# Attention with two gated layers: V's sums over four tokens from GpSimd to VectorE, and the second pooling at place 8

**Profiler page.** The page is one execution under the profiler, slowest core; times in us unless marked ns, Lnnn a source line. Parts: engine busy times, 40 slices in busy tenths (PEclk is TensorE's granted clock), DMA queues, the critical chain, the costliest instruction groups (busy, mean ns, idle before and its releaser), DMA issues.

```text
span 907.8 us, 17669 instructions
## 1 busy us (share of the span) xinstructions
PE 873.0 (96%) x6621; PEld 585.7 (65%) x6621; DVE 504.5 (56%) x1215; ACT 469.0 (52%) x1299; POOL 104.2 (11%) x139
## 2 busy tenths in 40 slices
PE   6888799999999999999999999999999999999998
PEld 4566577877778777777788865455464554554553
DVE  5887677384585774854734747155174173371540
ACT  4787557567565564653744655164173261451540
POOL 5202323013041023320210000000000000000000
PEclk9999999999999999999999999999999999999999
DMA  9803321614302224010000400000000000000000
GB/s 262 299 24 100 98 96 31 212 52 123 120 28 76 60 69 126 27 29 15 1 2 1 186 1 1 24 13 1 35 0 12 23 0 22 13 0 23 13 1 35
DMA packets 26534, 51.09 MB, mean 56 GB/s; under 512 B 1952, under 2 KB 9312, under 8 KB 26464
## 3 DMA queue, kind: packets, MB, share of 16 engines
q1 hardware_dynamic: 26464, 50.16, 17.4%
HBM read 45.43 MB, written 4.72 MB: 55 GB/s over the span
## 4 chain that ended last, share of the span: by engine, by line
PE 84%; DVE 8%; ACT 4%; issue 2%; POOL 1%; DMA 0%; SPq 0%; DVEq 0%; ACTq 0%; POOLq 0%
PE psum L850 36%; PE psum L953 21%; PE psum L901 19%; PE psum L319 2%; PE psum L272 2%; PE psum L292 2%; DVE g_words L887 1%; PE psum L265 1%; ACT prob L384 1%; DVE region L676 1%; PE psum L311 1%; POOL prob L406 1%; DVE g_words L334 1%; DVE gs L877 1%; DVE stat L397 1%
## 5 line engine op out<-in xcount | busy, mean ns | idle before, releaser
L850 PE MATMUL psum<-xs_words,region 128*128 128x288 f16 (+1 forms) x2688 | 388.7, 303 | 10.7 <-DVE gs L877 9.7
L850 PEld LDWEIGHTS psum<-xs_words,region 128*128 128x128 f16 x2688 | 258.1, 98 | 130.9 <-DVE gs L877 12.4
L901 PE MATMUL psum<-g_words,region 128*128 128x288 f16 x1536 | 202.4, 287 | 1.4 <-DVE region L676 1.4
L953 PE MATMUL psum<-region,g_words 128*128 128x512 f16 x864 | 188.3, 379 | 0.0
L901 PEld LDWEIGHTS psum<-g_words,region 128*128 128x128 f16 x1536 | 147.7, 98 | 39.7 <-DVE region L676 1.6
L953 PEld LDWEIGHTS psum<-region,g_words 128*128 128x128 f16 x864 | 84.6, 98 | 100.1
L934 DVE TENSOR_SCALAR region<-region 128x384 f32<-128x384 f32 x96 | 34.5, 360 | 136.9 <-ACT region L925 136.9
L406 POOL TENSOR_TENSOR prob<-prob,stat 96x408 f32<-96x408 f32 (+1 forms) x80 | 65.6, 820 | 327.5 <-DVE stat L399 327.5
L925 ACT ACTIVATE region<-psum,x_scl 128x384 f32<-128x384 f32 x96 | 55.8, 581 | 62.1 <-PE psum L850 62.1
L384 ACT ACTIVATE prob<-g_words,stat 96x102 f32<-96x102 f32 x192 | 70.1, 371 | 5.8 <-DVE stat L361 5.8
L962 ACT ACTIVATE region<-psum,x_scl 128x512 f32<-128x512 f32 x18 | 12.3, 682 | 111.0 <-PE psum L953 111.0
(11 more groups left out here) (83 smaller groups left out, 738.3 us busy)
## 6 DMA issues: line engine op xcount, KB each, us to landing
x_all<-in_w_out SPq DMA_DIRECT2D x16, 512.0 KB, 8.1
x_all<-in_w_in SPq DMA_DIRECT2D x16, 512.0 KB, 5.8
region<-in_w_out SPq DMA_DIRECT2D x10, 512.0 KB, 7.6
region<-in_v_win SPq DMA_DIRECT2D x16, 306.0 KB
region<-in_k_t SPq DMA_DIRECT2D x8, 582.0 KB, 4.4
region<-in_q_t SPq DMA_DIRECT2D x16, 288.0 KB, 3.5
out<-region SPq DMA_DIRECT2D x18, 256.0 KB, 2.0
region<-in_w_in SPq DMA_DIRECT2D x8, 512.0 KB, 16.7
```

Of the source, the lines that this page charges most:

```text
L850: mm = pe.matmul(dst, w[:, a, f // FG, c, P * (f % FG):P * (f % FG) + P], xs[:, b, c, :], start=(c == 0 and (a, b) == (0, 0)), stop=(c == ...
L901: mm = pe.matmul(dst, w_out1_parts[:, a, d, f, :], g1[:, b, f, :], start=(f == 0 and (a, b) == (0, 0)), stop=(f == FC - 1 and (a, b) == PA ...
L953: mm = pe.matmul(dst, g2[:, b, f, P * o:P * o + P], w_out2_parts[:, a, f, :], start=(f == 0 and (a, b) == (0, 0)), stop=(f == FC - 1 and ( ...
```

**Timings so far.**

| what | value |
| --- | --- |
| median of three runs | 911.95 us (911.76 to 912.35) |
| the profiled execution, its span | 909.59 us, 907.8 us |
| busy TensorE, VectorE, ScalarE, GpSimd | 873.0, 504.5, 469.0, 104.2 us |
| granted TensorE clock, mean of the span | 0.998 |

**Computes.**

```
q_d = q.reshape(B, H, Sd, factor, D).mean(axis=3)
k_d = k.reshape(B, H, Sd, factor, D).mean(axis=3)
v_d = v.reshape(B, H, Sd, factor, D).mean(axis=3)
out_d = sm_attn(q_d, k_d, v_d)
out_up = np.repeat(out_d, factor, axis=2)
...
attn_out = out_up + out_local          # out_local: attention in a band of |i - j| < 4
...
h = x @ w_in;  x = (h * sigmoid(h)) @ w_out          # first layer
h = x @ w_in;  x = elu(h) @ w_out                    # second layer
```

**Modification.** For the first batch GpSimd sums V as before, with three additions per pair. For the others VectorE does one reduction per pair. Three of a batch's four pairs are summed in the output phase of the tile ahead (places 24, 27, 30 in the first tile; 17, 23, 28 in later ones), the last one in place 12 of the batch's own tile, each at the head of VectorE's attention work of its place. The second pooling of q and k goes from place 4 to place 8 in all tiles but the first. The loads of V's rows are issued in the order in which the buffer comes free.

```
-        def pool_v(pool, base, r, j, first):
...
-            pool.tensor_tensor(rows[0], rows[0], rows[1], ALU.add).then_inc(v_halved, 1)
-            pool.tensor_tensor(rows[2], rows[2], rows[3], ALU.add).then_inc(v_halved, 1)
-            pool.wait_ge(v_halved, 2 * pair + 2)
-            if not first:
-                pool.wait_ge(valued, STEPS * (u - 2) + DSTEPS)
-            pool.tensor_tensor(v_pool[0:SPH, par, j], rows[0], rows[2], ALU.add).then_inc(v_pooled, 1)
...
+        def dve_v(dve, base, r, j):
+
+            u = base + r
+            dve.wait_ge(vraw_in[2 * r + j], 32 * (u >> 2) + 32)
+            dve.wait_ge(valued, STEPS * (u - 2) + DSTEPS)
+            dve.tensor_reduce(v_pool[0:SPH, r, j], v_raw[0:SPH].rearrange("p k f d -> p k d f"), AX.X,
+                              ALU.add).then_inc(v_pooled, 1)
...
-        STEADY = planned(STEADY_BURSTS, (1, 2), [0, 4], by_pair(STEADY_BURSTS, (1, 2)))
+        STEADY = planned(STEADY_BURSTS, (1, 2), [0, 8], by_pair(STEADY_BURSTS, (1, 2)))
...
+        V_AHEAD, V_LAST = ([24, 27, 30], [17, 23, 28]), [12]
+
+        def dve_v_at(dve, t, hf, place):
+            ahead = V_AHEAD[t > 0]
+            if hf and t < NT1 - 2 and place in ahead:
+                n = ahead.index(place)
+                dve_v(dve, 2 * t + 4, n // 2, n % 2)
+            if not hf and place in V_LAST:
+                n = PAIRS - len(V_LAST) + V_LAST.index(place)
+                dve_v(dve, 2 * t + 2, n // 2, n % 2)
+
         def dve_attention(dve, t, hf, place):
             base, plan = 2 * t + 2, plan_of(t)
+            dve_v_at(dve, t, hf, place)
             for r in steps_at(plan.pool, place):
                 dve_pool(dve, base, r, False, hf)
...
-                if t % 2 == 1:
-                    load_rows(u - 2, 0, 1)
-                    load_windows(u - 1, 1, 0)
-                    load_rows(u - 1, 1, 0)
-                    load_rows(u - 1, 1, 1)
                 load_qk(u, 0, hf, False)
                 if hf == 0:
                     load_rows(u, 0, 0)
                 load_windows(u, 0, hf)
+                if hf == 0:
+                    load_rows(u, 0, 1)
...
                 load_qk(u + 1, 1, hf, False)
-                if hf:
-                    load_windows(u + 1, 1, hf)
+                if hf == 0:
+                    load_rows(u + 1, 1, 0)
+                load_windows(u + 1, 1, hf)
+                if hf == 0:
+                    load_rows(u + 1, 1, 1)
...
-                    if s % 2 == 0 and s < PAIRS and t % 2 == 1:
-                        for j in range(2):
-                            pool_v(pool, base, s // 2, j, False)
-                    pool_norm(pool, base, s, False)
+                    normalise(pool, base, s, False)
```

More of the change, by code:

```diff
@@ L399, in dve_recip, with normalise @@
             dve.reciprocal(inv, total).then_inc(recipd, 1)
-        def pool_norm(pool, base, s, first):
+        def normalise(engine, base, s, first):
             u, par, i = unit_of(base, s)
             rows, n, w = (SPH, 2, SP) if i < DSTEPS else (QB, 4, KW)
-            pool.wait_ge(recipd, STEPS * u + i + 1)
+            engine.wait_ge(recipd, STEPS * u + i + 1)
             own = prob[0:rows, s % 2, 0:n * w].rearrange("p (n w) -> p n w", n=n)
-            pool.tensor_tensor(own, own,
+            engine.tensor_tensor(own, own,
                                stat[0:rows, s % 2, 3, 0:n].unsqueeze(2).broadcast_to([rows, n, w]),
@@ L444, in dve_values, with pool_v @@
             last.then_inc(o_used, 1)
-        def pool_v(pool, base, r, j, first):
[L448 to L452, removed]
+        def pool_v(pool, r, j):
+            pair = 2 * r + j
+            rows = [v_raw_first[pair][0:SPH, :, f, :] for f in range(FACTOR)]
+            pool.wait_ge(vraw_in[pair], 32)
             pool.tensor_tensor(rows[0], rows[0], rows[1], ALU.add).then_inc(v_halved, 1)
@@ L455, in pool_v @@
             pool.wait_ge(v_halved, 2 * pair + 2)
-            if not first:
-                pool.wait_ge(valued, STEPS * (u - 2) + DSTEPS)
-            pool.tensor_tensor(v_pool[0:SPH, par, j], rows[0], rows[2], ALU.add).then_inc(v_pooled, 1)
+            pool.tensor_tensor(v_pool[0:SPH, r, j], rows[0], rows[2], ALU.add).then_inc(v_pooled, 1)
+        def dve_v(dve, base, r, j):
[4 more added lines that the diff above has]
+                              ALU.add).then_inc(v_pooled, 1)
         def pe_keep_warm(pe, n):
@@ L500, in slot_pool @@
             if 0 <= k - 1 < SEG:
-                pool_norm(pool, 0, k - 1, True)
+                normalise(pool, 0, k - 1, True)
             if k in V_SLOT:
-                pool_v(pool, 0, V_SLOT.index(k) // 2, V_SLOT.index(k) % 2, True)
+                pool_v(pool, V_SLOT.index(k) // 2, V_SLOT.index(k) % 2)
         Plan = namedtuple("Plan", "scores turn values stats recip take pool exp evict")
@@ L537, in pe_attention @@
                 pe_scores(pe, base, s, False, hf)
+        V_AHEAD, V_LAST = ([24, 27, 30], [17, 23, 28]), [12]
[7 more added lines that the diff above has]
+                dve_v(dve, 2 * t + 2, n // 2, n % 2)
         def dve_attention(dve, t, hf, place):
             base, plan = 2 * t + 2, plan_of(t)
+            dve_v_at(dve, t, hf, place)
             for r in steps_at(plan.pool, place):
                 dve_pool(dve, base, r, False, hf)
+            if t < NT1 - 2:
+                for r in steps_at(STEADY.pool, place - 2 * FC):
+                    dve_pool(dve, base + 2, r, False, 1 - hf)
             for s in steps_at(plan.recip, place):
```

**Effect.** Run time went up by 0.66%.

The changed kernel took 916.8 us (median of six runs, 915.23 to 920.12) against 911.01 us (six runs, 909.4 to 912.35): a ratio of 1.0066, interval 1.0045 to 1.0087. It is slower by 0.66%. Its profiled execution took 915.23 us, with a span of 913.5 us against 907.8. TensorE's granted clock, the share of its full speed, was on average 0.998 in five of 24 later runs of the kernel before (908.6 to 910.3 us), 0.996 in ten (910.4 to 912.9 us) and lower in nine, and in none of the six of the changed kernel above 0.994.

The account below looks back on a forecast made before the run. The prediction took TensorE to bound the kernel, so only its idle time could change. It summed -5.8 us of gate waits and +2.2 us of added sums to -3.6 us, for 908.3 us, range 905.3 to 911.3.

Parts of the forecast that it names:

- the cost of these three sums: VectorE sums ahead of operations TensorE needs: +1.1 us in the first tile, +0.4 in the third, +0.7 in the fifth.
- the slack ahead of each place: Third tile: 0.8 us before TensorE's spread; first: TensorE already awaits the chain; fifth: it already waits 0.7 us.
- 1.2 us per sum: Each added VectorE reduction of 1,024 elements a partition, estimated from 1.34 us for 1,152.
- the strongest way to a slower kernel: Rows of V late at place 28, behind weight loads in third and fifth tile; gate's waits only move; 913.5 us.
- The way in which the gate's waits would only move four places on: With late rows of V, the gate's waits move from place 8 to place 12, for 913.5 us.
- TensorE bounds this kernel, so only its idle time in the tiles can change: Whole kernel: the forecast's starting claim, counting only changes in TensorE's idle time.
- The gain of 5.8 us: Second, fourth and sixth tile: nearly all of TensorE's 6.3 us idle time for the late gate comes back.
- Both of its causes: Gate late in VectorE's order: second pooling ahead of reciprocals and score statistics; GpSimd's twelve additions per batch delaying normalisations.

**Why the prediction was wrong.**

The forecast was 3.6 us faster; the kernel became 5.8 us slower. The main cause of the slowdown is where the new sums stand in VectorE's order. Three of them were put directly ahead of operations that TensorE awaits at once: the sums of the exponentials in place 24 of the first tile, and the maximum over the next tokens at the end of the third and the fifth tile. TensorE's waits there grew by 1.83, 1.54 and 3.16 us, and the longest wait, 3.83 us, was followed by the clock of 1.2 GHz, for 1.68 us more. With the same sums, equally long, put behind the reciprocals and behind the split of the next tokens, the kernel took 905.7 us against 910.4 of the kernel before, where the change as made took 916.8 against 911.0; the waits for the maximum fell from 5.6 to 0.4 us.

- The step that failed is the cost of these three sums. That they stand in TensorE's way was forecast, at 1.1, 0.4 and 0.7 us, 2.2 in all; the waits grew by 6.5 us. The 4.3 us between the two figures are, to within 0.2, the length of the sums (three times 0.72) and late rows of V (0.56 and 1.73); the slack ahead of each place was read rightly.
- The length: 1.2 us per sum was estimated from reductions over neighbouring words. The new sum adds words 512 bytes apart and took 1.92 us; over neighbouring words, with nothing else changed, it took 1.21 us and the kernel 910.7 us. The Trainium skill (SBUF — State Buffer, in the part Door 1) says that accesses that move to a new 16-byte line each time pay a penalty; these two durations agree with it.
- The late rows of V were named, as the strongest way to a slower kernel, but left out of the sum. They belonged in it: one buffer serves four pairs, and a load can only be issued when the sum before it is done. Behind other loads the rows came 0.56 us late in the third and 1.73 us late in the fifth tile. Without the reload the kernel took 912.5 us. The way in which the gate's waits would only move four places on did not come about.
- The clock: "TensorE bounds this kernel, so only its idle time in the tiles can change" held for the waits, but in the fifth tile the work behind the idle time became slower too: the granted clock fell to 0.50 behind the wait of 3.83 us. It stayed at full behind one of 2.03 us at the same point of the program when nothing was reloaded. The forecast had no term for that. In that run without the reload the clock also fell behind a wait of 2.16 us in the first tile, where the changed kernel's did not; so its cost can't be read off the length of a wait here.
- The gain of 5.8 us, from the waits for the gate in the tiles that open a batch, was sized too high: 4.7 us came, 1.5 to 1.6 us in each. Both of its causes had a share. The second pooling at place 8, done alone, brought 907.7 us from 910.4 and 3.4 us in these tiles; taking the additions off GpSimd added some 1.4 us. A wait of 0.7 us per tile stayed, behind the pooling at its new place and the statistics of place 10.
- The sum with measured terms: -4.7 us of gain, +6.5 us of waits, +1.7 us of clock in the fifth tile, together +3.5. The profile's remaining 2.2 us lie mostly in the clock at the end of the first tile (1.7) and before the first output phase (0.6). The first of these also showed with the second pooling moved alone, where the first tile is that of the kernel before. Whether the change makes it more frequent stays open.

**What to carry to other kernels.**

Work moved to an engine that is half idle cost nothing here only behind what the bounding engine awaits, and inside an idle gap that was long enough; four sums were worth some 10 us by standing one or a few operations later. Price a moved operation with a row of the same access pattern, stride included, and put a buffer's turn-around (sum, issue, the loads ahead of it, landing) into the sum whenever one buffer serves several steps. A way to the other side that can be read from the rows deserves a price in the sum, and not only a mention. When several edits come in one change, time them apart: the move of the second pooling alone, one number in the code, was faster by 0.3%, and the whole change slower by 0.7%.

**What the runs showed of the hardware.**

- A VectorE reduction of 72 x 1,024 f32 to 72 x 256 took 1.92 us with its four words 512 bytes apart and 1.21 us with them side by side.
- The granted TensorE clock was 0.50 (1.2 of 2.4 GHz) from 364.0 to 365.5 us of the changed kernel, after 3.83 us of idle TensorE. After 2.03 us of idle time at the same point it stayed at 1.00. But after 2.16 us of idle time in the first tile it was 1.00 in one profile and 0.50 in another (101.7 to 103.0 us, without the reload), for the same work. At the end of the first tile, where several waits stand close together (1.40 and 2.86 us among them), the same order of work showed full speed in one profile and 24 matmuls in 4.79 instead of 3.11 us in another.
- Beside GpSimd's work VectorE's operations were longer. In the kernel before the tiny operation on 96 x 4 sums took 1.51 us where it took 0.15 in the first tile, and in the fifth tile a split of weights took 1.75 us where the one ahead of it took 1.28, while the addition that ran beside it took 1.71 us instead of 0.72.
- A load of V's rows that ended 3.1 to 3.2 us after the sum before it where nothing else was in the queue (second, fourth and sixth tile of the kernel before) was slower in a full one: it took 6.3 us from issue (351.65 us) to the start of the next sum (357.97 us) in the fifth tile of the changed kernel, with weights, q and k issued ahead of it.
